# Attention's f32 matrix products as products of f16 pairs, split where they lie in PSUM

## What was changed

Every f32 operand of the attention's products becomes a high part in f16 and a low part, the f16 of what is left: k and q transposed (`kq_hi`, `kq_lo`), the masked Gram matrices (`NA_hi`, `NA_lo`), k times beta (`kc_hi`, `kc_lo`), the solution (`U_hi`, and as `U_lo` the correction that TR computes) and the state (`S_hi`, `S_lo`). A product becomes high by high, high by low and low by high (NU: two, since its moving operand is the high part alone). Scale factors are put in so that the parts stay in the range of f16. The Gram matrices are masked in place in their PSUM bank, then split there by ScalarE and VectorE; the gated product of the MLP stays in the value bank and is split there, one block earlier than before. Some operations go to another engine: k squared from GpSimd to ScalarE, the scaling of x from VectorE to ScalarE.

Constants, tiles and the order of the splits:

```diff
-V_SCALE = 256.0
+K_SCALE = 64.0
+N_SCALE = 1024.0
+V_SCALE = 32.0
+S_SCALE = N_SCALE * V_SCALE / K_SCALE
+Y_SCALE = K_SCALE * S_SCALE
...
-        kc = sb(a, "kc", [P, 3, H, DP], F32)
-        kqT = sb(a, "kqT", [P, 3, PAIRS, 2, P], F32)
-        NA = sb(a, "NA", [P, 3, H, 2, P], F32)
+        kc = sb(a, "kc", [P, H, D], F32)
+        kc_hi = sb(a, "kc_hi", [P, 3, H, DP], F16)
+        kc_lo = sb(a, "kc_lo", [P, 3, H, DP], F16)
+        q_raw = sb(a, "q_raw", [P, 2, PAIRS, P], F32)
+        kq_hi = sb(a, "kq_hi", [P, 3, PAIRS, 2, P], F16)
+        kq_lo = sb(a, "kq_lo", [P, 3, PAIRS, 2, P], F16)
+        NA_hi = sb(a, "NA_hi", [P, 3, H, 2, P], F16)
+        NA_lo = sb(a, "NA_lo", [P, 3, H, 2, P], F16)
...
-        hid = sb(b, "hid", [P, 2, 4 * P], F32)
+        sil = sb(b, "sil", [P, 2, 4 * P], F32)
...
+        def splits(u, block):
+
+            if block == "O0" or block == "O1":
+                return u, f"V{int(block[1]) + 1}"
+            if block == "O2" and u.c + 1 < UNITS:
+                return u.back(-1), "V0"
+            return (u, "V0") if block == "G1" and u.c == 0 else (u, None)
```

GpSimd:

```diff
-                    nc.gpsimd.tensor_tensor(k_sq[:, :, :], k_raw[:, u.par, :, :], k_raw[:, u.par, :, :], ALU.mult).then_inc(s_psq, 1)
...
+                elif step == "kn":
+                    pool.wait_ge(s_qhi, u.count(1, 1))
+                    nc.gpsimd.tensor_tensor(kq_lo[:, u.tri, :, 1, :], q_raw[:, u.par, :, :], kq_hi[:, u.tri, :, 1, :], ALU.subtract).then_inc(s_qlo, 1)
...
+                elif step == "P2":
+                    pool.wait_ge(s_kchi, u.count(1, 1))
+                    nc.gpsimd.tensor_tensor(kc_lo[:, u.tri, :, 0:D], kc[:, :, :], kc_hi[:, u.tri, :, 0:D], ALU.subtract).then_inc(s_kclo, 1)
...
-                    pool.wait_ge(s_iev, iev(u, f"GA{2 * half + 1}"))
+                    pool.wait_ge(s_nhi, gram(u, 2 * half + 1))
...
-                nc.gpsimd.tensor_tensor(Noff[:, u.par, level % 2, hs, :], NA[:, u.tri, hs, 0, :], mask, ALU.mult).then_inc(s_pm, 1)
+                nc.gpsimd.tensor_tensor(Noff[:, u.par, level % 2, hs, :], NA_hi[:, u.tri, hs, 0, :], mask, ALU.mult).then_inc(s_pm, 1)
...
+                    nc.gpsimd.tensor_tensor(S_lo[:, :, :], St[:, :, :], S_hi[:, :, :], ALU.subtract).then_inc(s_Slo, 1)
```

ScalarE:

```diff
+                if step[:2] == "GA":
+                    i = int(step[2])
+                    act.wait_ge(s_gd, gram(u, i))
+                    h = i // 2 * HH + i % 2
+                    nc.scalar.copy(NA_hi[:, u.tri, h:h + 3:2, :, :], src.rearrange("p (m w t) -> p m w t", m=2, w=2)).then_inc(s_nhi, 1)
+                if step == "P1a":
+                    act.wait_ge(s_pkc, u.count(1, 1))
+                    if u.back(3).exists():
+                        act.wait_ge(s_cmm, cmm(u.back(3), "KU"))
+                    nc.scalar.copy(kc_hi[:, u.tri, :, 0:D], kc[:, :, :]).then_inc(s_kchi, 1)
...
+                    nc.scalar.copy(U_hi[:, :, :], psC[:, 0:DM].rearrange("p (h d) -> p h d", h=H)).then_inc(s_ca, 1)
+                if step == "TR":
+                    act.wait_ge(s_cmm, cmm(u, "TR"))
+                    nc.scalar.copy(U_lo[:, :, :], psC[:, 0:DM].rearrange("p (h d) -> p h d", h=H)).then_inc(s_ca, 1)
...
+                    nc.scalar.activation(k_sq[:, :, :], k_raw[:, u.par, :, :], ACT.Square).then_inc(s_psq, 1)
+                elif step == "kn":
+                    loaded(act, s_q, u, q_loads)
+                    if u.back(3).exists():
+                        act.wait_ge(s_cmm, cmm(u.back(3), "Y"))
+                    nc.scalar.activation(q_raw[:, u.par, :, :], q_raw[:, u.par, :, :], ACT.Copy, scale=K_SCALE).then_inc(s_qup, 1)
+                    act.wait_ge(s_qup, u.count(1, 1))
+                    nc.scalar.copy(kq_hi[:, u.tri, :, 1, :], q_raw[:, u.par, :, :]).then_inc(s_qhi, 1)
...
+                    nc.scalar.activation(xn[:, :], psY[:, 0:DM], ACT.Copy, scale=small_m[:, 2:3]).then_inc(s_xn, 1)
...
-                    nc.scalar.copy(hid_hi[:, n % 2, :], hid[:, n % 2, :]).then_inc(s_hhi, 1)
+                    nc.scalar.copy(hid_hi[:, n % 2, :], psV[:, :]).then_inc(s_hhi, 1)
```

VectorE:

```diff
-                    nc.vector.tensor_scalar(xn, psY[:, 0:DM], y, 1.0 / V_SCALE, ALU.mult, ALU.mult).then_inc(s_norm, 1)
...
+            def low_of(u, step):
+
+                src = xbank(u, step)[:, :]
+                if step == "KT":
+                    dve.wait_ge(s_iea, iea(u, step))
+                    nc.vector.tensor_tensor(kq_lo[:, u.tri, :, 0, :], src.rearrange("p (i t) -> p i t", i=PAIRS),
+                                            kq_hi[:, u.tri, :, 0, :], ALU.subtract).then_inc(s_iev, 1)
+                elif step[:2] == "GA":
+                    i = int(step[2])
+                    dve.wait_ge(s_nhi, gram(u, i))
+                    h = i // 2 * HH + i % 2
+                    nc.vector.tensor_tensor(NA_lo[:, u.tri, h:h + 3:2, :, :], src.rearrange("p (m w t) -> p m w t", m=2, w=2),
+                                            NA_hi[:, u.tri, h:h + 3:2, :, :], ALU.subtract).then_inc(s_iev, 1)
 
             def inv(step, u):
+                n = imm(u, step) - 1
+                if n > 0:
+                    low_of(Unit(IMM_STEP[n][0]), IMM_STEP[n][1])
...
-                        done = nc.vector.scalar_tensor_tensor(NA[:, u.tri, h, :, :], src[:, 2 * P * m:2 * P * (m + 1)].rearrange("p (w t) -> p w t", w=2),
-                                                              beta[:, u.par, h:h + 1], causal[:, :, :], ALU.mult, ALU.mult)
-                    done.then_inc(s_iev, 1)
+                        block = src[:, 2 * P * m:2 * P * (m + 1)].rearrange("p (w t) -> p w t", w=2)
+                        done = nc.vector.scalar_tensor_tensor(block, block, beta[:, u.par, h:h + 1], causal[:, :, :], ALU.mult, ALU.mult)
+                    done.then_inc(s_gd, 1)
...
-                    nc.vector.tensor_tensor(U[:, :, :], c_all, U1[:, :, :], ALU.add).then_inc(s_cd, 1)
...
-                    nc.vector.tensor_tensor(hid[:, n % 2, :], psV[:, :], hid[:, n % 2, :], ALU.mult).then_inc(s_hid, 1)
-                if block in SPLITS and piece == 3:
-                    n = group(u, SPLITS[block])
+                    nc.vector.tensor_tensor(psV[:, :], psV[:, :], sil[:, n % 2, :], ALU.mult).then_inc(s_hid, 1)
...
-                    nc.vector.tensor_tensor(hid_lo[:, n % 2, :], hid[:, n % 2, :], hid_hi[:, n % 2, :], ALU.subtract).then_inc(s_hlo, 1)
+                    nc.vector.tensor_tensor(hid_lo[:, n % 2, :], psV[:, :], hid_hi[:, n % 2, :], ALU.subtract).then_inc(s_hlo, 1)
```

TensorE:

```diff
-                        mm = nc.tensor.matmul(dst[:, 2 * P * m:2 * P * (m + 1)], kqT[rows, u.tri, pair, 0, :],
-                                              kqT[rows, u.tri, pair, :, :].rearrange("p w t -> p (w t)"), start=True, stop=True)
+                        for n, (w, x) in enumerate(((kq_hi, kq_hi), (kq_hi, kq_lo), (kq_lo, kq_hi))):
+                            mm = nc.tensor.matmul(dst[:, 2 * P * m:2 * P * (m + 1)], w[rows, u.tri, pair, 0, :],
+                                                  x[rows, u.tri, pair, :, :].rearrange("p w t -> p (w t)"), start=(n == 0), stop=(n == 2))
...
-                        mm = nc.tensor.matmul(psC[:, 2 * D * i:2 * D * (i + 1)], kqT[:, t, i, 0, :], St[:, i, :], start=True, stop=True)
+                        for n, (w, x) in enumerate(((kq_hi, S_hi), (kq_hi, S_lo), (kq_lo, S_hi))):
+                            mm = nc.tensor.matmul(psC[:, 2 * D * i:2 * D * (i + 1)], w[:, t, i, 0, :], x[:, i, :], start=(n == 0), stop=(n == 2))
...
-                        mm = nc.tensor.matmul(psC[:, D * h:D * (h + 1)], NA[:, t, h, 0, :], U1[:, h, :], start=True, stop=True)
+                        for n, w in enumerate((NA_hi, NA_lo)):
+                            mm = nc.tensor.matmul(psC[:, D * h:D * (h + 1)], w[:, t, h, 0, :], U_hi[:, h, :], start=(n == 0), stop=(n == 1))
...
-                        nc.tensor.matmul(psY[:, 2 * D * i:2 * D * (i + 1)], kqT[:, t, i, 1, :], St[:, i, :], start=True, stop=False,
-                                         skip_group_check=True)
+                        for n, (w, x) in enumerate(((kq_hi, S_hi), (kq_hi, S_lo), (kq_lo, S_hi))):
+                            nc.tensor.matmul(psY[:, 2 * D * i:2 * D * (i + 1)], w[:, t, i, 1, :], x[:, i, :], start=(n == 0), stop=False,
+                                             skip_group_check=True)
                         for h in (2 * i, 2 * i + 1):
-                            mm = nc.tensor.matmul(psY[:, D * h:D * (h + 1)], NA[:, t, h, 1, :], U[:, h, :], start=False, stop=True,
-                                                  skip_group_check=True)
+                            for n, (w, x) in enumerate(((NA_hi, U_hi), (NA_hi, U_lo), (NA_lo, U_hi))):
+                                mm = nc.tensor.matmul(psY[:, D * h:D * (h + 1)], w[:, t, h, 1, :], x[:, h, :], start=False, stop=(n == 2),
+                                                      skip_group_check=True)
...
```

(131 more changed lines are left out.)

54 lines of the change are left out of this document (22 added, 32 removed).

## The program it belongs to

```python
k_n = k / (np.linalg.norm(k, axis=-1, keepdims=True) + 1e-06)
for t in range(S):
    y[:, :, t] = np.einsum('bhd,bhde->bhe', q[:, :, t], state)
    v_old = np.einsum('bhde,bhd->bhe', state, kt)
    state = state + bt[:, :, :, None] * np.einsum('bhd,bhe->bhde', kt, vt - v_old)
...
x = y as (tokens, 384)
xn = x / sqrt(mean(x * x) + 1e-06) * rms_g
x = (silu(xn @ w_gate) * (xn @ w_val)) @ w_out          # d_ff 1536
h = x @ w_in                                            # d_ff 2048
out = (h * tanh(softplus(h))) @ w_out2
```

## Baseline

| | before |
|---|---|
| time, median of 3 runs | 1348.42 us (1341.31 to 1348.7) |
| the profiled execution's own time | 1344.0 us |
| its span | 1342.0 us |
| TensorE busy | 1275.4 us, 95% |
| VectorE busy | 639.9 us, 48% |
| ScalarE busy | 471.5 us, 35% |
| GpSimd busy | 472.0 us, 35% |
| TensorE's mean granted clock | 0.986 |

### One profiled run, no edit

The page is one execution under the profiler, slowest core; times in us unless marked ns, Lnnn a source line. Parts: engine busy times, 40 slices in busy tenths (PEclk is TensorE's granted clock), DMA queues, the critical chain, the costliest instruction groups (busy, mean ns, idle before and its releaser), DMA issues.

```text
span 1342.0 us, 34781 instructions
## 1 busy us (share of the span) xinstructions
PE 1275.4 (95%) x15303; PEld 1131.2 (84%) x15303; DVE 639.9 (48%) x1094; ACT 471.5 (35%) x881; POOL 472.0 (35%) x292
## 2 busy tenths in 40 slices
PE   4679999999999999999999999999999999999998
PEld 2357899999999999999999999999888888888886
DVE  6557556555566656555565555544422121222111
ACT  2333333333333333333333333333623232323222
POOL 4546555555555555555555555500000000000000
PEclk9689999999999999999999999999999999999999
DMA  4220000000010000000000000004300000000000
GB/s 129 77 89 19 15 19 26 20 26 26 26 26 26 26 26 26 26 26 14 20 26 20 26 26 20 14 8 155 100 24 24 24 24 24 24 24 24 1 24 24
DMA packets 40324, 44.36 MB, mean 33 GB/s; under 512 B 6000, under 2 KB 34288, under 8 KB 39792
## 3 DMA queue, kind: packets, MB, share of 16 engines
q1 hardware_dynamic: 40176, 42.15, 10.2%
HBM read 32.70 MB, written 9.44 MB: 31 GB/s over the span
## 4 chain that ended last, share of the span: by engine, by line
PE 68%; POOL 16%; issue 9%; DVE 4%; DMA 1%; ACT 1%; SPq 0%; ACTq 0%; POOLq 0%; DVEq 0%
POOL Noff L599 16%; PE bank L1126 15%; PE bank L1141 15%; PE bank L1088 11%; PE bank L976 8%; PE bank L1101 7%; PE bank L1039 3%; DVE NA L807 2%; PE bank L991 2%; PE bank L1030 2%; PE bank L1005 1%; PE bank L1007 1%; PE bank L1014 1%; PE bank L965 1%; PE bank L1021 1%
## 5 line engine op out<-in xcount | busy, mean ns | idle before, releaser
L599 POOL TENSOR_TENSOR Noff<-NA,const 128x1024 f16<-128x1024 f32 (+1 forms) x192 | 372.5, 1957 | 239.8 <-DVE NA L807 235.4
L921 DVE TENSOR_TENSOR g_lo<-gg,g_hi 128x512 fp32r<-128x512 f32 x96 | 66.5, 692 | 277.8 <-ACT gg L732 277.7
L1088 PE MATMUL bank<-xT_hi,wg_hi 128*128 128x128 f16 x864 | 159.0, 220 | 0.0
L1088 PE MATMUL bank<-xT_lo,wg_hi 128*128 128x128 f16 x864 | 158.5, 219 | 0.0
L1088 PE MATMUL bank<-xT_hi,wg_lo 128*128 128x128 f16 x864 | 158.4, 219 | 0.0
L1101 PE MATMUL bank<-hid_hi,wo_hi 128*128 128x128 f16 x864 | 157.3, 219 | 0.6 <-DVE hid_lo L870 0.5
L1088 PE MATMUL bank<-xT_hi,wv_hi 128*128 128x128 f16 x864 | 157.9, 219 | 0.0
L1088 PE MATMUL bank<-xT_lo,wv_hi 128*128 128x128 f16 x864 | 157.7, 219 | 0.0
L1088 PE MATMUL bank<-xT_hi,wv_lo 128*128 128x128 f16 x864 | 157.6, 219 | 0.0
L1101 PE MATMUL bank<-hid_lo,wo_hi 128*128 128x128 f16 x864 | 157.1, 219 | 0.0
L1101 PE MATMUL bank<-hid_hi,wo_lo 128*128 128x128 f16 x864 | 157.1, 219 | 0.0
(11 more groups left out here) (111 smaller groups left out, 2900.9 us busy)
## 6 DMA issues: line engine op xcount, KB each, us to landing
stage<-w_out SPq DMA_DIRECT2D x7, 768.0 KB, 4.5
k_raw<-k_tok SPq DMA_DIRECT2D x24, 192.0 KB, 2.4
kqT<-q_col SPq DMA_DIRECT2D x48, 96.0 KB, 2.4
v_raw<-v_tok SPq DMA_DIRECT2D x24, 192.0 KB, 3.4
x_col<-x2T SPq DMA_DIRECT2D x24, 192.0 KB, 2.0
xt_lo<-x_col SPq DMA_DIRECT2D x6, 768.0 KB, 4.4
out_col<-ot SPq DMA_DIRECT2D x6, 768.0 KB, 3.3
stage<-w_in SPq DMA_DIRECT2D x3, 1024.0 KB, 6.3
```

The lines of the kernel that those rows point to most:

```text
L599: nc.gpsimd.tensor_tensor(Noff[:, u.par, level % 2, hs, :], NA[:, u.tri, hs, 0, :], mask, ALU.mult).then_inc(s_pm, 1)
L921: nc.vector.tensor_tensor(g_lo[:, x.f % 4, :], gg[:, x.f % 2, :], g_hi[:, x.f % 4, :].bitcast(F32), ALU.subtract).then_inc(s_glo, 1)
L1088: mm = nc.tensor.matmul(out[:, m * P:(m + 1) * P], w[:, k, f * P:(f + 1) * P], x[:, u.par, k, :], start=(k == 0 and i == 0), stop=(k == KT ...
```

## On the chip

The kernel now needs 3.6% more time.

The changed kernel takes 1396.05 us (1394.63 to 1396.85, 4 runs) beside 1348.56 us (1341.31 to 1350.97) for the kernel before: 1.0355 times as long, 95% interval 1.0317 to 1.0392. The profiled execution's span is 1392.8 us. TensorE's busy time fell from 1275.4 to 1205.6 us, and the time still rose by 47.5 us.

What follows compares the result with a forecast made beforehand. The prediction took TensorE to bound the kernel in the middle stretch: 5.5 us saved per unit less 1 us of new stalls, 4.5 us on some 23 units, 104 us. Predicted 1243 us, 8 in 10 between 1215 and 1285.

Steps and rivals of the forecast that it cites:

- What TensorE would save: Per unit of 128 tokens: 10.6 us of f32 products removed, 5.1 us of f16 products added, TensorE loses 5.5 us.
- What the other engines would gain in work: Per unit: ScalarE about 6 us, VectorE about 1 net, GpSimd about 1.5; all below 25 us, under TensorE's 30.6.
- 1 us of new stalls: Charge per unit for Gram banks held for three evacuations with three banks rotating, and GpSimd's masks starting one ScalarE copy later.
- GpSimd's 187 us of waiting for the Gram matrices: GpSimd's masks already waited 186.8 us for VectorE over 650 us before the change; cited for the stall charge.
- The strongest way to the other side: Held Gram banks and VectorE's and ScalarE's in-order queues stall TensorE over 5.5 us per unit; near 1365 us; slower 0.04.

## Afterwards

### Why the prediction was wrong

The forecast was 1243 us, faster by 105; the kernel took 1396 us, slower by 47.

**What TensorE would save: nearly right.** The forecast took 10.6 us of f32 products per unit out and put 5.1 us of f16 products in. In the trace after, NU takes 0.40 us instead of 1.80, KS 0.51 instead of 0.92, Y 1.1 instead of 2.7, and a Gram step 0.77 instead of 1.06, where 0.66 was taken. That is 5.6 us of new work and 5.0 saved, 0.5 less than forecast, most of it in the Gram steps. By busy time at the full clock, in the kernel with two of GpSimd's new subtractions put later in its order, it is 31.1 us per unit after and 35.3 before, 4.2 saved. In the changed kernel TensorE's busy time fell by 70 us in all; its products at the low clock take longer.

**What the other engines would gain in work: right.** Per unit of 38.0 us, ScalarE is busy for 18.2 us (13.3 before), VectorE for 22.4 (21.4) and GpSimd for 21.2 (19.6). None is full.

**What failed: the stalls, that is the step from "none of them is full" to "1 us of new stalls" per unit.** TensorE's new stall, a wait for the level-2 mask (`Noff` for the second level of the inversion), is 5.5 us per unit, and the low clock behind it costs 1.6 us more: together more than the 5.0 us that TensorE saves. Busy time says how much an engine does, not what stands behind what in its queue. GpSimd works its instructions off in order. The change put the subtraction for the state's low part, which has to wait for the update of the state at the end of the chain, ahead of the level-2 mask, which needs none of it; the subtraction for k times beta was put there too. Before, the mask followed the one ahead of it at once; after, it starts 4.4 us later, 2.7 us of them in idle waiting for the state and 1.7 us in the two subtractions.

Before, the mask was done 2.7 us ahead of the product that reads it; after, it comes 5.5 us late. Without the 4.4 us it would have been done at 414.9 us, 1.0 us after TensorE came to it at 413.9. So 4.4 us of the stall are the order of GpSimd's queue, and the last 1.0 us is that GpSimd's masks start later beside TensorE's products than they did (the first of the three started 6.2 us ahead of the product that reads it, and 2.4 us after the change). The forecast read GpSimd's 187 us of waiting for the Gram matrices as a sign of stalls; before the change those waits cost TensorE little, since its longest wait for any mask was 0.2 us.

The 2.7 us for the state are in part a queue too, VectorE's: the last product for the state started at 411.7 us, but VectorE updated the state from 413.65 us, behind an operation on 128x8 values that ended with GpSimd's masks and two operations of the inversion. This is read from the trace; no run changed VectorE's order.

**The main cause of the slowdown is shown by a run:** with the state's subtraction put later in GpSimd's order, and nothing else changed, the kernel took 1320.8 us, 75 us less, and the wait shrank from 5.5 to at most 2.1 us; with the subtraction for k times beta moved as well, it took 1300.3 us, 3.3% faster than before the change (interval 3.0 to 3.5%). So the change's gain was there, and the order of one queue gave it away.

**Why slower and not just equal:** the wait alone, 5.5 us, about cancels the 5.0 us saved. The low clock behind it makes most of the difference: with TensorE kept busy by idle products during that wait, the kernel took 1358.5 us, 37.6 us less than the changed kernel and 1.0% more than the one before (interval 0.8 to 1.3%). A longer lead-in, below, adds to the difference.

**The strongest way to the other side, as forecast: the size nearly right, the place in the main wrong.** It named a stall of over 5.5 us per unit and 1365 us (1396 measured, with the low clock that it did not count), and laid it to Gram banks held for three evacuations and to the queues of VectorE and ScalarE. The queue was GpSimd's, which it did not name there; VectorE's stood behind it, as said. Cutting the third evacuation of each bank to 2 of 128 columns took 17 us off the changed kernel (1378.7 us) and left the wait at 5.46 us.

**What the forecast left out: the lead-in.** The first product of the state's chain starts at 84.3 us instead of 72.7, and stays at 84.8 us with both subtractions moved. There TensorE does not bound the kernel (it is busy for 63 of the first 120 us); the chain of waits to that point runs through the Gram copies of VectorE and ScalarE, GpSimd's masks and the loads of the weights. With the third evacuation of the Gram banks cut short, that product came at 80.8 us, and at 82.2 with both subtractions moved as well, so about 3 of the 11.6 us belong to it; the cause of the rest stays open.

**What is left between 1300 and 1243 us:** the lead-in's 12 us, and units of 33.7 us instead of the forecast 31.6, 2.1 us in each of 23. The unit's chain then runs through four Gram matrices on VectorE and ScalarE and 10 us of masks on GpSimd. With the third evacuation cut short as well, the time was 1283.9 us, so those evacuations are worth 16 us. In the trace of the kernel with both moved, TensorE still waits 0.9 us for a mask twice per unit and 0.3 us for VectorE's `Pm` twice, about 2.5 us in each unit; what sets these waits was not tried further.

### What to carry to other kernels

When the engine that bounds a kernel is made faster, read for each thing it waits for what stands ahead of it in its producer's queue, and what that in turn waits for; a low busy share of the producer says nothing on it. A short instruction that waits for the end of a long chain belongs behind everything in its queue that another engine needs sooner. A stall of TensorE of several microseconds is to be priced with the low clock behind it, here 1.6 us behind each 5.5.

### What the runs showed of the hardware

Masks on GpSimd cost about the same from f16 as from f32: 128x1024 took 2154 ns after and 2208 ns before, 128x512 took 1156 and 1158 ns. The Trainium skill, "GPSIMD Engine Reference", section 3.1, gives about 2.6 cycles per element for an operation with two inputs at 1.2 GHz, an estimate of 2.2 us for 1024 elements; the trace agrees.

VectorE's subtraction on two SBUF tiles was slow while GpSimd ran, and from PSUM it was not: splitting the gated product took 1216 ns on average (674 to 2000) from SBUF and 671 ns (637 to 693) from its PSUM bank. Before, one that began inside two of GpSimd's masks took 2.00 us (at 426.18 us) and one in a gap of GpSimd 0.68 (at 421.32 us); after, one inside two masks took 0.64 (at 420.73 us). That gave VectorE back 1.6 us per unit, and is part of why its load hardly grew. On the other hand an operation on 128x8 values, which now adds and scales at once (L845), falls into GpSimd's masks in nearly every unit. In one unit of the kernel after it started at 411.31 us, took 1.49 us and ended with the masks (412.80 and 412.77 us), where its median before was 158 ns. The Trainium skill, "SBUF — State Buffer", section "Who interferes with whom", says that VectorE and GpSimd share a port pair that one instruction holds to its end, that an operation with both inputs in SBUF contends for it with one of GpSimd's that reads SBUF, and that an operation with constants, as the one on 128x8 values, can ask for it in a fast mode. The times agree; whether this one ran in that mode no run here shows.

After 5.46 us without work TensorE's products ran at half rate for 3.4 us, 12 in 1.28 us instead of 0.67. The step of 0.107 us between two products and that of 0.056 are those that the Trainium skill, "TensorE: Matmul & The Clock Gate", section "Wait — 56ns, not 53.3ns?", gives for its two clock levels. With waits of TensorE of up to 1.4 us, in the kernel with both subtractions moved, the granted clock stayed at 0.98 to 1.00.
